# Moving the second expert slice ahead of the scores in TensorE's step

### What does this kernel compute?

```
scores = q @ k.T / 8                       # 2 x 8 heads, 576 x 576, head size 64
keep the 32 largest of each row, softmax, attn @ v
x = attention output, 1152 x 512
h = x @ w_in ; x = (h * sigmoid(h)) @ w_out          # 512 -> 2048 -> 512
P = exp(x @ w_gate - max), 8 rounds of row and column normalisation
out = sum over e of P[:, e] * (relu(x @ w1[e]) @ w2[e])   # 8 experts, 512 -> 1024 -> 512
```

### Which lines change?

TensorE's program moves one call: the second slice of a step is issued right behind the first, ahead of scores, values and spread sums. No other engine's order changes, and no operation is added or taken out.

```diff
             for step in STEPS:
                 silu_slice(slice_at(step, 0))
+                silu_slice(slice_at(step, 1))
                 if step < NT + FIRST_SLICE:
                     keep_clock(ps_m[:, 1, 0:P], 4)
                 if step + 1 < ALL:
                     scores_of(step + 1)
                 if 0 <= step - 3 < ALL:
                     weigh_values(step - 3)
                 if 0 <= step - 3 < ALL:
                     spread_sums(step - 3)
-                silu_slice(slice_at(step, 1))
                 if step < NT + FIRST_SLICE:
                     keep_clock(ps_m[:, 1, 0:P], 6)
                 if 0 <= step - 2 < ALL:
                     transpose_probs(step - 2)
                 transpose_head(head_at(step + 2), units_by(step - 3))
```

### What does the profiler show before the change?

One profiled execution on the slowest core, in us unless ns is written; L12 is line 12 of the kernel. 1 busy time (PEld: TensorE's weight loads), 2 busy tenths in 40 slices (PEclk: granted clock), 3 DMA queues, 4 the chain that ended last, 5 costly groups with the idle time before them and its releaser, 6 DMA issues.

```text
span 1280.7 us, 25345 instructions
## 1 busy us (share of the span) xinstructions
PE 1236.7 (97%) x8520; PEld 1087.1 (85%) x8520; DVE 818.6 (64%) x2314; ACT 542.2 (42%) x1288; POOL 634.2 (50%) x578
## 2 busy tenths in 40 slices
PE   6999999999999999999999999999999999999998
PEld 5777788887888899797898898898898898998997
DVE  5889989989988427874544644544644644644643
ACT  4777777767777342231322322322321421422410
POOL 4998757757767344624614615515515515515500
PEclk9999999999999997999999999999999999999999
DMA  4874655645535631101011011011011011011001
GB/s 131 262 267 157 257 215 165 239 141 223 208 124 221 253 142 67 66 1 66 1 67 66 0 66 66 0 66 66 0 66 66 0 66 66 0 66 66 0 0 74
DMA packets 72941, 130.25 MB, mean 102 GB/s; under 512 B 42016, under 2 KB 42016, under 8 KB 63648
## 3 DMA queue, kind: packets, MB, share of 16 engines
q1 hardware_dynamic: 72864, 129.27, 28.5%
HBM read 110.12 MB, written 19.14 MB: 101 GB/s over the span
## 4 chain that ended last, share of the span: by engine, by line
PE 73%; DVE 8%; POOL 8%; issue 5%; ACT 5%; DMA 0%; SPq 0%; ACTq 0%; DVEq 0%; POOLq 0%
PE banks L472 22%; PE banks L474 21%; PE banks L473 21%; DVE parts_f L1170 2%; ACT wd_hi L837 2%; POOL probs L1357 2%; PE banks L508 2%; PE banks L541 2%; PE banks L517 1%; POOL lower L1370 1%; POOL lower L1364 1%; POOL g_lo L1315 1%; POOL wd_lo L1320 1%; PE banks L619 1%; DVE upper_left L1005 1%
## 5 line engine op out<-in xcount | busy, mean ns | idle before, releaser
L1320 POOL TENSOR_TENSOR wd_lo<-wd_raw,wd_hi 128x512 fp32r<-128x512 f32 x80 | 100.8, 1289 | 422.5 <-ACT wd_hi L837 415.5
L472 PE MATMUL banks<-xo_lo,w_hi 128*128 128x288 f32 x896 | 270.2, 302 | 9.5 <-DVE parts_f L1170 4.9
L473 PE MATMUL banks<-xo_hi,w_lo 128*128 128x288 f32 x896 | 265.4, 296 | 0.0
L474 PE MATMUL banks<-xo_hi,w_hi 128*128 128x288 f32 x896 | 264.4, 295 | 0.0
L472 PE MATMUL banks<-wd_lo,h_hi 128*128 128x512 f32 x576 | 227.5, 395 | 0.0
L474 PE MATMUL banks<-wd_hi,h_hi 128*128 128x512 f32 x576 | 227.3, 395 | 0.0
L473 PE MATMUL banks<-wd_hi,h_lo 128*128 128x512 f32 x576 | 227.2, 394 | 0.0
L1249 DVE SCALAR_TENSOR_TENSOR x<-banks,plan_e,x 128x512 f32<-128x512 f32 x126 | 94.5, 750 | 205.3 <-PE banks L474 205.3
L1170 DVE TENSOR_TENSOR parts_f<-banks,parts_f 128x288 f32<-128x288 f32 x320 | 143.9, 455 | 88.2 <-PE banks L474 56.8
L933 ACT ACTIVATE h_hi<-parts_f 128x288 fp32r<-128x288 f32 x192 | 83.7, 445 | 241.9 <-DVE parts_f L1170 241.7
L472 PEld LDWEIGHTS banks<-xo_lo,w_hi 128*128 128x128 f32 x896 | 168.9, 189 | 18.4 <-DVE parts_f L1170 8.7
(11 more groups left out here) (118 smaller groups left out, 2477.4 us busy)
## 6 DMA issues: line engine op xcount, KB each, us to landing
wu_raw<-in_moe_w_dram SPq DMA_DIRECT2D x32, 512.0 KB, 4.1
wd_raw<-in_moe_w_dram SPq DMA_DIRECT2D x32, 512.0 KB, 6.4
wu_hi<-kept_up_hi SPq DMA_DIRECT2D x14, 1024.0 KB, 5.6
wu_lo<-kept_up_lo SPq DMA_DIRECT2D x14, 1024.0 KB, 8.0
wd_hi<-kept_down_hi SPq DMA_DIRECT2D x14, 1024.0 KB, 6.1
wd_lo<-kept_down_lo SPq DMA_DIRECT2D x14, 1024.0 KB, 8.5
q_nat<-in_q_dram SPq DMA_DIRECT2D x64, 72.0 KB, 2.1
wu_raw<-in_moe_w_in_dram SPq DMA_DIRECT2D x8, 512.0 KB, 4.8
```

The costliest lines, as they stand in the source:

```text
L472: pe.matmul(to, a_hi, b_lo, start=first, stop=False, skip_group_check=added)
L473: pe.matmul(to, a_lo, b_hi, start=False, stop=False, skip_group_check=added)
L474: return pe.matmul(to, a_hi, b_hi, start=False, stop=last, skip_group_check=added)
L1320: pool.tensor_tensor(w_lo[stream][:, slot, piece, :], raw[stream][:, piece, :], w_hi[stream][:, slot, piece, :].bitcast(F32), ALU.subtract ...
```

### How fast was the old version?

| what | value |
|---|---|
| median of 3 runs | 1285.21 us (1284.24 to 1286.4) |
| profiled execution | 1282.49 us, span 1280.7 us |
| TensorE (PE) busy | 1236.7 us, 97% |
| VectorE (DVE) busy | 818.6 us, 64% |
| ScalarE (ACT) busy | 542.2 us, 42% |
| GpSimd (POOL) busy | 634.2 us, 50% |
| from 220 to 260 us of the span: PE, DVE, ACT, POOL busy | 39.11, 36.45, 29.99, 28.06 of 40 us |

### Faster or slower?

Run time went up by 3.6%.

The changed kernel takes 1330.2 us (median of 4 runs, 1329.21 to 1331.26) against 1284.72 us for the kernel before in the same comparison: a ratio of 1.0359, 95% interval 1.0341 to 1.0376. It is slower, by about 45 us, twice what was predicted.

A forecast was written before the change was run, and what follows sets the result against it. TensorE, busy 97% of the loop's span, was taken as the bound. Waits of 23 x 1.25 = 29 us, less 3.8 us for probabilities and a few us of small waits, gave net +22 us: 1307 us, range 1294 to 1318.

The forecast's parts named there:

- The forecast of this wait: Between scores and transposes, steps without values: TensorE waits for the exponential, 23 steps at 1.25 us, 29 us.
- a slower first pass that the wait would hide: First pass behind the scores takes 0.33 where others take 0.13, a cost hidden by TensorE's wait for the exponential.
- the give-back: In the loop: the 3.8 us wait for copied probabilities goes, and a few us of other small waits may be absorbed.
- the second slice that asks for its bank sooner: At the moved second slice: asking for its bank sooner may cost a little; no figure given.
- the +22 us forecast: Whole kernel: net of the 29 us of waits added and the waits given back, +22 us, slower at chance 0.92.
- the first gain: Values come 1.8 us later, so their wait for the copied probabilities, 3.8 us, goes.
- The rival: In the loop: other engines run ahead, only probability waits go, about 1281 us; chances 0.04 faster, 0.04 the same.

### Why the direction was right and the size half of what came

**The main cause.** TensorE is the bound in the loop, and the second slice was not only work there: it covered the time from the scores to the transposes in which ScalarE copies the new scores and then makes the exponential that the transposes need. With the slice issued ahead of the scores, TensorE waited for that exponential 22 times, 33.4 us in all, with nothing to do in the steps without values. These waits are most of the 45 us lost. Shown directly: with ScalarE's exponential put ahead of its copy, and TensorE's order as changed, the kernel took 1301.6 us and not 1330.2, and those waits were gone; the same edit in the kernel before moved nothing (ratio 0.9991, interval 0.9975 to 1.0007).

**The forecast of this wait was right, its size a little low.** The prediction said that 23 steps would each lose 1.25 us, 29 us together, because the exponential comes 1.45 us after the scores and only values and spread sums are left to cover it. It took 0.2 us off each wait for a slower first pass that the wait would hide. The trace has 22 waits of about 1.5 us (the 23rd step makes no scores any more), so this term is 33.4 us, and no run shows the 0.2 us. That the run with the exponential first gave back 28.6 us, so near to 29, is in part luck: in it the transposes' 4.6 us of waits for copied values and most of the lower clock went too, and 10.4 us more of waits for VectorE came. That the exponential could not go first although its input was ready at 242.63 us, while ScalarE stood idle until 245.53 for the scores, is program order. The Trainium skill, "TensorE: Matmul & The Clock Gate", section "Architectural detail: the array is 16× 32×32, not 1× 128×128", says that ScalarE and VectorE take their instructions strictly in order; this trace agrees, with the exponential at 246.07 us, behind the copy.

**The step that failed is the give-back.** The prediction took off some 7 us for waits that would vanish, and left "a little" for the second slice that asks for its bank sooner. What it named did vanish: 4.6 us of waits for copied probabilities and 2.3 us for VectorE's g. But the slice and the scores behind it had covered more than one chain, and what opened in their place, near 20 us, the prediction put at "a little" or at nothing. This, and the 4 us by which the forecast wait was larger, are the 23 us between the +22 us forecast and the 45 measured. Over the whole loop TensorE's waits grew from 11.7 to 50.3 us, and the lower clock cost 7 to 8 us more; together that is nearly all of the 47.9 us by which the loop of the profiled execution grew. The terms that were missing or far too small:

- Transposes in steps with values now follow at once and wait for ScalarE's copy of those values: 4.6 us in 11 times, which cancels the first gain.
- In six steps the second slice is the first to read a g (the gated hidden layer) whose high part ScalarE makes only behind its copies of TensorE's last transposes, and whose low part GpSimd makes behind that. Before, TensorE covered this chain with the first slice and the scores; now the first slice stands there alone. In one such step the first slice began at 218.71 us, ScalarE began these copies at 218.96 and the high part at 220.71, and GpSimd the low part at 221.50, so that TensorE could go on at 222.44. It waited 11.1 us in these six steps where it had waited 3.6. With these six steps alone put back, the kernel took 1312.75 us, 17 us less; of these, 7.5 were waits for the exponential, 3.4 this wait, and the rest fits the clock below.
- The clock. In three of those steps, behind waits for the low part of 1.89, 2.14 and 2.14 us, TensorE's granted clock went from 1.00 to 0.50, the lower of its levels (1.2 of 2.4 GHz), for 4 to 10 us. It fell ahead of the wait for the exponential each time, so the longer wait alone came before it; two such steps, with waits of 2.13 and 1.92 us, kept 1.00. The scores took 1.33 us in two of the three steps and not 0.76. With short products that did nothing but fill the waits, the clock stayed at 1.00 in the loop and the kernel took 1323.3 us, 6.9 less. The Trainium skill, "TensorE: Matmul & The Clock Gate", section "HAM oscillation — how this bites in real kernels", describes a matmul loop whose waits for data bring the clock down, so that the work behind them runs at the lower one as well; this trace agrees in the direction, with scores of 1.33 us for 0.76 behind such waits.

Where the slice was moved only in steps with values, in which nothing waits long for the exponential, the kernel still took 1292.5 us, 9 us more than before. Added one behind the other, the runs give three parts: about 9 us from the steps with values, about 20 us from the other steps but the six (1312.75 less 1292.54), about 17 us from the six. They make up the 45 us. Of the first part, the traces show 6 us as longer waits for the low part of g and for VectorE to empty the banks; what lengthened them was not tested.

**The rival.** The strongest way to the other side was that the other engines would run ahead, the exponential would be ready, and the time would be about 1281 us. The runs speak against it: the copy ahead of the exponential waits for the very scores that TensorE makes last, so the wait does not shrink as TensorE falls behind. It measured 1.50 to 1.57 us in each of the 22 steps, from the first to the last, and ScalarE was itself idle for 2.04 us waiting for them.

**What stays open.** With the exponential first the kernel was still 18 us slower than before. TensorE's waits in its trace sum to 23.9 us against 11.7, 12.2 more, and the clock was at 0.50 for some 4 us around 163 us; the last three or four us were not traced. Whether GpSimd's low part could be made earlier was not tried.

### What carries over to other kernels?

Before moving a block of work on the engine that bounds a loop, look at what runs on other engines while it executes: list every wait that follows its old place, and add the chain from the last release to that wait, with the program order of the other engine in it. A chain that hangs on the bound engine's own latest output keeps its length; being late does not hide it. Count small covers too, and look at the granted clock behind the longest of the new waits.

### What did the runs show of the hardware that was not expected?

In the changed kernel the granted clock went from 1.00 to 0.50 within 1.5 us behind a single wait of 1.89 to 2.14 us, in three of five such steps. With the exponential first it did so behind one of four waits of 1.91 to 2.14 us. The steps with one wait of 1.5 us kept 1.00, and ten short passes in each long wait kept it at 1.00 in the whole loop. A long wait is not the only thing that came before a fall: behind the loop, in the kernel before as in the changed one, the clock fell to 0.50 while the gate's logits ran, products only 8 wide, with TensorE busy in all of a 5 us window (5.00 of 5). So the length of a wait alone does not tell here whether the clock falls.

And a product of two 128x128 tiles in f32 is two passes in the trace: ten products were twenty passes of together 2.50 us, five were ten passes of 1.38 us.
